# TensorE's order within a head of hashed attention: one cross product ahead of turning the maxima, one value product between two query tiles

**Profiler page.** How to read it: one execution, slowest core, us unless ns; L and a number is a source line. 1 busy time by engine, 2 the same in 40 slices (tenths; PEclk the granted TensorE clock), 3 DMA queues, 4 the chain that set the end, 5 groups by cost and what they waited for, 6 DMA issues and landing times.

```text
span 777.6 us, 11949 instructions
## 1 busy us (share of the span) xinstructions
PE 733.5 (94%) x4460; PEld 622.2 (80%) x4460; DVE 445.8 (57%) x771; ACT 345.8 (44%) x535; POOL 214.3 (28%) x187
## 2 busy tenths in 40 slices
PE   4899999999999987699999999999999999999996
PEld 3677777777777765699999999978888888888885
DVE  5667767777788778576666667843442223222221
ACT  2455555666655654145544445633343223232222
POOL 3246666556666661521100100000001100020002
PEclk9999999999999999599999999999999999999999
DMA  5774444444454302765557744530000100010001
GB/s 114 198 201 104 113 108 118 112 113 99 111 118 100 95 10 51 256 206 194 185 218 243 241 166 169 205 114 1 0 1 15 40 1 1 0 55 1 0 1 54
DMA packets 67482, 80.34 MB, mean 103 GB/s; under 512 B 41660, under 2 KB 44756, under 8 KB 66932
## 3 DMA queue, kind: packets, MB, share of 16 engines
q1 hardware_dynamic: 62420, 69.33, 30.5%
q0 software_dynamic: 2240, 7.34, 3.0%
q10 hardware_dynamic: 2784, 3.18, 1.2%
HBM read 56.53 MB, written 9.45 MB: 85 GB/s over the span
## 4 chain that ended last, share of the span: by engine, by line
PE 80%; DVE 9%; issue 5%; ACT 3%; DMA 2%; POOL 1%; SPq 0%; POOLq 0%; DVEq 0%; ACTq 0%
PE score_ps L1572 11%; PE score_ps L1574 11%; PE score_ps L1573 11%; PE out_pair L1572 7%; PE out_pair L1574 7%; PE out_pair L1573 7%; PE score_ps L1393 4%; PE out_pair L1467 3%; PE prep_ps L1379 2%; PE out_pair L1446 2%; DVE rowmax L1002 2%; PE out_pair L1448 2%; PE score_ps L1430 2%; PE out_pair L1447 2%; ACT probs L777 2%
## 5 line engine op out<-in xcount | busy, mean ns | idle before, releaser
L682 POOL TENSOR_TENSOR probs_lo<-probs,probs_hi 128x768 fp32r<-128x768 f32 x60 | 109.1, 1851 | 101.3 <-ACT probs_hi L781 101.3
L1333 DVE SCALAR_TENSOR_TENSOR y_all<-y_all,out_pair 128x512 f32<-128x512 f32 x48 | 33.0, 688 | 137.9 <-ACT y_all L915 137.9
L1210 DVE TENSOR_TENSOR w_lo<-w_raw,w_hi 128x1024 fp32r<-128x1024 f32 x74 | 90.2, 1221 | 20.0 <-ACT w_hi L791 20.0
L1002 DVE TENSOR_REDUCE rowmax<-score_ps 128x1 f32<-128x768 f32 x96 | 88.7, 951 | 15.4 <-PE score_ps L1393 14.9
L915 ACT ACTIVATE y_all<-out_pair,three 128x512 f32<-128x512 f32 x48 | 33.1, 690 | 139.2 <-PE out_pair L1574 139.2
L751 POOL DMA_INDIRECT out<-y_all,target_i x12 | 11.9, 990 | 289.0 <-ACT y_all L930 287.1
L1572 PE MATMUL out_pair<-yT_hi,w_hi 128*128 128x512 f32 x192 | 74.8, 390 | 1.7 <-issue 1.7
L1572 PE MATMUL score_ps<-w_hi,h_hi 128*128 128x512 f32 x192 | 75.0, 391 | 1.0 <-DVE h_lo L1340 1.0
L791 ACT ACTIVATE w_hi<-w_raw 128x1024 fp32r<-128x1024 f32 x74 | 75.3, 1053 | 0.4 <-issue 0.4
L1574 PE MATMUL score_ps<-w_hi,h_lo 128*128 128x512 f32 x192 | 74.7, 389 | 0.0
L1573 PE MATMUL score_ps<-w_lo,h_hi 128*128 128x512 f32 x192 | 74.7, 389 | 0.0
(11 more groups left out here) (226 smaller groups left out, 1708.2 us busy)
## 6 DMA issues: line engine op xcount, KB each, us to landing
w_raw<-in_moe_w SPq DMA_DIRECT2D x32, 1024.0 KB, 7.5
w_raw<-in_moe_w_in SPq DMA_DIRECT2D x4, 1024.0 KB, 5.9
w_raw<-in_moe_w_out SPq DMA_DIRECT2D x4, 1024.0 KB, 7.4
qk_raw<-in_q SPq DMA_DIRECT2D x16, 192.0 KB, 3.5
qk_raw<-in_k SPq DMA_DIRECT2D x16, 192.0 KB, 3.5
v_raw<-in_v SPq DMA_DIRECT2D x16, 192.0 KB, 2.4
k_pair<-q_ext SPq DMA_DIRECT2D x16, 192.0 KB, 3.0
k_pair<-qk_lo SPq DMA_DIRECT2D x16, 192.0 KB, 3.3
```

The costliest lines, as they stand in the source:

```text
L682: g.tensor_tensor(probs_lo[:, kc, 0:S], probs[:, kc, 0:S], probs_hi[:, kc, 0:S].bitcast(F32), ALU.subtract).then_inc(lo_done_p, 1)
L1002: v.reduce_max(rowmax[:, h.side, c:c + 1], score_ps[c % 2][:, 0:S], AX.X).then_inc(max_taken, 1)
L1210: return v.tensor_tensor(w_lo[side][:, cols], w_raw[side][:, cols], w_hi[side][:, cols].bitcast(F32), ALU.subtract)
```

**Old kernel.**

| | us |
|---|---|
| median of three runs | 782.94 |
| lowest, highest | 781.27, 783.44 |
| profiled execution, its own time | 779.55 |
| its span in the trace | 777.6 |
| PE busy (share of the span) | 733.5 (94%) |
| DVE busy | 445.8 (57%) |
| ACT busy | 345.8 (44%) |
| POOL busy | 214.3 (28%) |
| one head in the middle of the attention stage | 17.45 |

**Computes.**

```python
q_bits = (np.einsum('bhsd,dk->bhsk', q, proj) > 0)
k_bits = (np.einsum('bhsd,dk->bhsk', k, proj) > 0)
mask = q_bucket[:, :, :, None] == k_bucket[:, :, None, :]
scores = scale * np.matmul(q, k.transpose(0, 1, 3, 2))
scores = np.where(mask, scores, -1000000000.0)
scores = scores - np.max(scores, axis=-1, keepdims=True)
attn = np.exp(scores)
attn = attn / (np.sum(attn, axis=-1, keepdims=True) + 1e-09)
return np.matmul(attn, v)
```

**Modification.** TensorE's order alone is changed, in two places of its `head`. The value products of tile 0 of the previous head are issued between query tiles 0 and 1, where they stood behind both. The cross product of tile 1 is issued ahead of turning the maxima, where it stood behind. No instruction is added or removed, and the programs of the other engines are the same.

```diff
@@ def head(h, first=False, last=False, counted=None):
                 max_tile(h, 0, first)
+                values(0)
                 max_tile(h, 1, first)
-                values(0)
                 prepare(turn_qk, second=first)
                 values(1)
...
                 values(5)
                 cross(h, 0, last)
+                cross(h, 1, last)
                 turn_max(h, first, last)
-                cross(h, 1, last)
                 if not first:
                     turn_back(h.prev())
                 direct(h, 0, last)
```

**Effect.** Change in run time: -0.6%.

| | before | after |
|---|---|---|
| median, us (6 runs each) | 781.19 | 776.39 |
| profiled execution, its own time, us | 779.55 | 775.94 |
| its span, us | 777.6 | 774.1 |
| one head in the middle of the attention, us | 17.45 | 17.05 |
| first to last turning back (heads 1 to the tail), us | 259.6 | 255.0 |

The ratio of the times is 0.994, with a 95% interval of 0.9921 to 0.9959: the kernel became 4.8 us faster. The 782.94 us given for the kernel before is the median of its first three runs; over six it is 781.19. The length of a head is the same whichever row is followed; the first weight load of turning back, which is followed here, stands at 150.17 and 167.62 before (the 150.44 and 167.89 given above are not its starts).

A forecast was written before the change was run, and what follows sets the result against it. The prediction took a TensorE, ScalarE and GpSimd loop of 17.45 us a head as the attention's bound, closing at about 17.05 after; 782.9 - 5.8 = 777.1 us, predicted as 777.2, range 775.0 to 780.7.

The forecast's parts named there:

- Step 1: Second query tile: tile 0's value products fill its 0.40 us wait; not kept alone, since value tile 5 awaits GpSimd.
- Step 2: VectorE's chain before turning the maxima: last rowmax and negated maxima come 0.3 to 0.4 us earlier.
- Step 3: Before turning back: second cross product, some 0.36 us, fits the maxima wait; ScalarE's copies then bind; head about 17.05 us.
- Step 4: Whole attention: 14 heads at 0.40 us, about 5.6 us, and 0.2 for the first; 5.8 us off 782.9.
- The feared loss: VectorE's rowmax chain: the later second query tile delays the maxima 0.15 us a head, giving 785 us; slower had chance 0.03.

**Why the prediction was right.**

The forecast was 777.2 us, with 775.0 to 780.7 as range; measured were 776.39 us. The gain was 4.8 us where 5.8 were forecast. That the two times lie only 0.8 us apart is in part luck: the forecast started from 782.9 us, the median of three runs, and six runs gave 781.19, so a base 1.7 us too high and a gain 1.0 us too large partly cancel.

**The main cause.** The gain comes from the second cross product, which was moved ahead of turning the maxima. TensorE waited there for the negated maxima, 0.8 us in a head of the middle; the product, 0.35 us of work, now runs in that wait and is no longer between it and turning back. Alone, this move gave 0.9949 of the time before (0.9929 to 0.9968), against 0.994 (0.9921 to 0.9959) for the whole change, and a head of 17.11 to 17.14 us where it had been 17.45. The other move, value tile 0 between the first two query tiles, gave 0.9994 alone (0.9977 to 1.0011), nothing that the times can tell from zero; in the traces a head was 0.05 us shorter with it alone and 0.07 us shorter with it beside the first.

**Step 1, right: the filled wait at the second query tile isn't kept.** The value products of tile 0 went into TensorE's wait ahead of the second query tile. The 0.40 us wait for the exponential became a 0.39 us wait for GpSimd's last split of the probabilities. Before, value tile 5, the last of a head's value products, was loaded 0.05 us after that split ended, with no room to come earlier.

**Step 2, wrong: "the negated maxima come 0.3 to 0.4 us earlier".** The last rowmax did: counted from value tile 5 it ended at 0.52 us, where it was 0.86. The negated maxima came at 1.94 us, where they were at 2.01: 0.07 earlier. Between them lie three VectorE instructions on six elements a partition, and GpSimd's blending of 0.91 us runs beside them. In the trace of the kernel before:

```profile
164.73 0.96 DVE L1002 TENSOR_REDUCE rowmax<-score_ps 128x1 f32<-128x768 f32 x1
...
165.63 0.91 POOL L661 TENSOR_TENSOR blend<-alone,mean_sb 128x432 f32<-128x432 f32 x1
...
165.82 0.75 DVE L1007 TENSOR_SCALAR negmax<-rowmax 128x6 f32<-128x6 f32 x1
...
166.48 0.16 DVE L1008 TENSOR_SCALAR negmax_hl<-rowmax 128x6 fp32r<-128x6 f32 x1
166.67 0.17 DVE L1010 TENSOR_TENSOR negmax_hl<-negmax,negmax_hl 128x6 fp32r<-128x6 f32 x1
```

Before, the first lasted 0.75 us and ended at 166.57, the blending at 166.54; after, the second lasted 0.95 us and ended at 164.33, the blending at 164.31. With the blending held back behind them, in TensorE's old order, they lasted 0.17 and 0.16 us. So the maxima hung on GpSimd's own order (splits, the low part of the values, the blending), not on when VectorE had its last rowmax. The Trainium skill, page "SBUF — State Buffer", section "Who interferes with whom", has a rule for this: GpSimd and VectorE share a pair of SBUF ports as an exclusive lock, `tensor_scalar` is among the operations that can take it, and the second to issue blocks until the first is done. This case's traces agree in that the long instruction ends 0.02 to 0.03 us behind GpSimd's. They do not show who issued first: before, VectorE's row begins 0.19 us behind the blending's, but after the change it begins 0.02 us ahead of it (163.38 against 163.40) and is the long one all the same. The profile before showed the effect already, in an instruction of 0.75 us whose neighbour of the same shape takes 0.16; the prediction did not look there.

**Step 3, right: the product fits in, and ScalarE's copies are the next bound.** The step was that the second cross product fits into the wait for the maxima, and that turning back is then held by ScalarE's copies. Despite step 2 the cross product fitted, since the wait was 0.8 us long. Turning back started 0.14 us behind the end of the copies, and a head took 17.05 us, the forecast 17.05. That the number was hit so closely in spite of step 2 is luck: the maxima were to be early and the copies the bound, but the path through the late maxima ends at the same moment as that through the copies, both 2.40 us behind value tile 5. With the second cross product moved alone, the maxima 0.07 us later again, a head took 17.12 us. (The forecast's end of the copies, 167.24, adds two lengths that overlap by 0.11 us; they ended at 166.87 + 0.26 = 167.13, and the hand-over is 0.14 us, so the sum is off by 0.03 only.) With the blending held back as well, the maxima came 0.8 us earlier and the head stayed at 17.03 to 17.11 us; with the old order and the blending held back it was 17.07 to 17.13. Both ways of removing the wait for the maxima arrive at the same loop. What TensorE still waits for in it are GpSimd's last split (0.38 us ahead of value tile 5) and ScalarE's copies; no run made either of the two faster, so that they close the loop is read from these waits and not tested.

**Step 4, the sum: the number of heads was too high.** Fourteen heads at 0.40 us and 0.2 us for the first gave 5.8 us. Measured from one turning back to the next, nine heads in the middle gave 3.61 us, 0.40 each, but the head in which VectorE routes the first half lost 0.20, the start lost 0.08 instead of gaining 0.2, and the last heads gained 0.42, 0.33, 0.14 and 0.04. With 0.26 in the first interval it makes 4.5 us. The routing head took 17.63 us before and 17.64 with the second move alone: turning back came earlier, but the routing did not. The VectorE instruction ahead of it waits for GpSimd and started 0.28 us behind turning back before, 0.61 with the second move alone and 0.65 with both. That is 0.33 and 0.37 us later, about what a head gains elsewhere; that it eats up the gain of this head is read from the rows and not tested. Another 0.19 us is lost (17.83 with both) by the first move: value tile 0, ahead of the second query tile, waits there for VectorE's split (its matmul 0.90 us, with the second move alone 0.16).

**Behind the attention.** The first product of the experts started 323.72 - 318.99 = 4.73 us earlier, but the span is only 3.5 us shorter. Its weight load, before and after:

```profile
323.72 0.29 PEld L1572 LDWEIGHTS score_ps<-xT_hi,w_hi 128*128 128x128 f32 x1 [0.22 <-issue]
```
```profile
318.99 0.29 PEld L1572 LDWEIGHTS score_ps<-xT_hi,w_hi 128*128 128x128 f32 x1 [0.22 <-issue]
```

Two things account for it. TensorE, which from 305 to 320 us had been busy for only 5.8 of 15 us before and 7.8 after, ran the experts' first products at a granted clock of 0.50 of full speed (1.2 GHz) for 4.4 us before and 5.8 us after. From the windows before and after:

```profile
327.00:331.00 4.00, 4.00 (x33) 4.00 (x32) 1.67 (x3) 1.68 (x4) 4.00 (x2) 0.86 0.91 311
```
```profile
323.00:327.00 4.00, 4.00 (x30) 4.00 (x30) 1.56 (x3) 1.67 (x3) 4.00 (x2) 0.77 0.86 326
```

(The columns: the stretch and its length, the busy time of PE, PEld, DVE, ACT and POOL with the number of instructions, then granted clock, DMA share and GB/s.) Each product takes 0.213 us there instead of 0.111, so that 1.4 us more of it cost 0.7 us. And the first product of a later stage waited 2.3 us where it had waited 1.7. Whether either hangs on the change is open. Over the six profiles, one of each kernel, the stretch at the clock of 0.50 lasted 2.8 to 5.8 us, which cannot tell the order from chance; the wait was 2.1 to 2.3 us in all five other profiles and 1.7 only before. The time alone varies by as much: six runs of the kernel after lay between 774.96 and 779.08 us.

**The feared loss did not come.** It was that the later second query tile would delay the maxima by 0.15 us a head. The pair of row maxima at the moved query tile took 2.00 us instead of 1.81, but there was room behind it, and nothing of it reached the maxima.

**What to carry to other kernels.**

On an engine that runs in order, look for the last wait ahead of the step that closes the loop, and put independent work there; here that kept 0.33 us a head. Work put into an earlier wait of the same engine moved that wait on to the next late producer, and kept 0.05. Before counting on an operand that comes earlier, look at each instruction of the chain that makes it: one that lasts several times its neighbour of the same shape and ends with another engine's instruction may be held up by that engine, and a run that moves the other's instruction settles it. And look for the one turn of a loop that carries extra work; there a reordering that gains 0.4 us in every other turn lost 0.2 us, and holding GpSimd's blending back cost 2.2 us.

**What was not expected of the hardware.**

- A VectorE `tensor_scalar` on 128x6 elements takes 0.16 to 0.17 us by itself and up to 0.98 us beside a GpSimd `tensor_tensor` of 0.90 to 0.95 us, ending within 0.03 us of it.
- Both engines can pay: where VectorE's split of 128x768 (two SBUF inputs) fell beside GpSimd's, it took 2.47 us instead of 0.96, and GpSimd's four took 8.28 us instead of 7.27.
- Holding back 2 us of GpSimd work by 0.8 us in TensorE's old order, though GpSimd stood idle for 4.2 us before its next splits, cost 2.2 us in a single head (19.84 us instead of 17.63), through VectorE's order.
